# A gated MLP in three groups of 512 rows instead of four of 384, and two pieces of work moved from VectorE to GpSimd

## What was changed

Three things are changed. The MLP has a block of 512 rows (TB), so three groups of four tiles; the normed rows have one buffer instead of two, and the rows of the next group are turned and split during the output product, after its first tile. All twelve gathered tiles have places of their own. The first group has 512 rows, of which three tiles (TE) are gathered after the first six experts and the fourth after the seventh. In the first prefix level VectorE takes 34 columns and GpSimd 14. The sums of squares of the first two pieces of keys are made by GpSimd; the floor that VectorE added in that instruction is added as the bias of the logarithm and in the refinement.

```diff
-    TB = 384
+    TB = 512
-    XN_BANK = (0, 1, 6)
+    XN_BANK = (0, 1, 2)
+    FIXED = 384
+    TR = NT - FIXED // P
+    TE = (NTOK - FIXED - (E - EARLY) * CAP) // P
...
-        XNT = [placed(f"XNT{n}", at, 2, KM, TB) for n, at in enumerate((0, 21504))]
+        XNT = placed("XNT", 0, 2, KM, TB)
...
-    DV = 36
+    DV = 34
...  GpSimd
-                pool.wait_ge(s["rest_prod"], 2 * j + 2)
+                pool.wait_ge(s["rest_done"], 4 * j + 2)
...
                 pool.tensor_tensor(QH[:, rows], A[:, rows], qq[:, rows].unsqueeze(2).broadcast_to([P, PS, 2, D]),
                                    ALU.mult).then_inc(s["q_scaled"], 1)
+                if p < 2:
+                    pool.wait_ge(s["inv_squares"], 2 * p + 2)
+                    pool.tensor_tensor(TMP[:, p, 0], TMP[:, p, 0], TMP[:, p, 1], ALU.add).then_inc(s["inv_summed"], 1)
...
-            fetch_y(0, EARLY * CAP)
+            fetch_y(range(TE), EARLY * CAP)
+            pool.wait_ge(y_stored[EARLY % 2], 16 * MB * (2 + EARLY // 2))
+            fetch_y(range(TE, TO), (EARLY + 1) * CAP)
...
-            fetch_y(1)
-            for g in range(2, NTB):
-                pool.wait_ge(s["xn_turned"], KM * (g - 1))
-                fetch_y(g)
+            fetch_y(range(TO, 2 * TO))
+            pool.wait_ge(s["xn_turned"], KM)
+            fetch_y(range(2 * TO, NT))
...  ScalarE
-                act.activation(TMP[:, p % 2, 1], TMP[:, p % 2, 0], ACT.Ln, scale=2.0 ** LIFT)\
+                act.activation(TMP[:, p % 2, 1], TMP[:, p % 2, 0], ACT.Ln, scale=2.0 ** LIFT,
+                               bias=floor_bias[:, 0:1])\
...
-                    if last and FT - 1 - TO <= f < FT - 1:
-                        sum_squares(f - (FT - 1 - TO))
+                    if last and FT - 1 - TE <= f < FT - 1:
+                        sum_squares(f - (FT - 1 - TE))
                 if last:
+                    for t in range(TE, TO):
+                        sum_squares(t)
                     root(0)
...
-                        if XN_AT - 5 <= f < XN_AT - 2:
-                            sum_squares((g + 1) * TO + f - (XN_AT - 5))
-                        if f == XN_AT - 2:
+                        if XN_AT - TO <= f < XN_AT:
+                            sum_squares((g + 1) * TO + f - (XN_AT - TO))
+                        if f == XN_AT:
                             root(g + 1)
-                        if f == XN_AT:
-                            xn_high(g + 1)
                 h2_high(g * FT2 + FT2 - 1)
+                if g + 1 < NTB:
+                    xn_high(g + 1)
...  VectorE
-                refine(w, u, u, 0.0)
+                refine(w, u, u, FLOOR if p < 2 else 0.0)
...
             finish_piece(0)
             finish_piece(1)
-            inv_sum(0)
             finish_piece(2)
-            inv_sum(1)
             finish_piece(3)
...
                 for t in range(TO):
                     out_evac(g * TO + t)
+                    if g + 1 < NTB and t == 0:
+                        xn_low(g + 1)
...  TensorE
-                    if f == XN_AT and g + 1 < NTB:
-                        turn_xn(g + 1)
...
-                if g + 1 < NTB:
-                    pe.wait_ge(s["xn_split"], (g + 2) * KM)
                 for t in range(TO):
+                    if t == 1 and g + 1 < NTB:
+                        turn_xn(g + 1)
```

More of the change, by code:

```diff
@@ L82, in gated_scan_moe_glu_kernel @@
     XN_AT = 10
-    XN_BANK = (0, 1, 6)
+    XN_BANK = (0, 1, 2)
     NYG = 2 * TO
-    TR = NT - TO
-    NR = NX - TB // C
+    FIXED = 384
+    TR = NT - FIXED // P
+    NR = NX - FIXED // C
     EARLY = 6
-    assert NTOK - TB - (E - EARLY) * CAP >= TB
+    TE = (NTOK - FIXED - (E - EARLY) * CAP) // P
+    assert TE == TO - 1 and NTOK - FIXED - (E - EARLY - 1) * CAP >= TB
     PC = F2 // (E // 2)
@@ L141, in gated_scan_moe_glu_kernel, with h2 @@
         HT = placed("HT", 44544, 2, FT, MW)
-        SO = placed("SO", 27264, FT2, DM, dt=fp32)
-        WO = placed("WO", 2304, 2, FT2, DM)
-        XNT = [placed(f"XNT{n}", at, 2, KM, TB) for n, at in enumerate((0, 21504))]
-        HT2 = placed("HT2", 41472, 2, FT2, TB)
-        HF = placed("HF", 25344, 2, TB, dt=fp32)
+        SO = placed("SO", 27648, FT2, DM, dt=fp32)
+        WO = placed("WO", 3072, 2, FT2, DM)
+        XNT = placed("XNT", 0, 2, KM, TB)
+        HALF2 = FT2 // 2
+        HT2 = [placed(f"HT2_{n}", at, HALF2, 2, TB) for n, at in enumerate((41472, 26112))]
+        HF = placed("HF", 24576, 2, TB, dt=fp32)
+        def h2(f, a):
+            return HT2[f // HALF2][:, f % HALF2, a, :]
         arena = sb("arena", [P, ARENA])
@@ L210, in gated_scan_moe_glu_kernel @@
         more_xt, more_h = region(39168, KM, P), region(39552, FT, P)
[L212 to L215, removed]
+        YG = [region(at + n * DM, DM) for at in (25728, 22528, 49920) for n in range(TO)]
+        SG = region(21504, 2, TB)
+        OS = region(48000, 2, DM)
+        SQ = [region(at, DM) for at in (27264, 47616)]
         ident = sb("ident", [P, P])
@@ L219, in gated_scan_moe_glu_kernel @@
         tiny_bias, lift_bias = sb("tiny_bias", [P, 1]), sb("lift_bias", [P, 1])
+        floor_bias = sb("floor_bias", [P, 1])
         early = sb("early", [P, 1])
@@ L284, in gated_scan_moe_glu_kernel @@
             inv_summed inv_ready
-            a_scaled prefix_prod prefix_done block_end x_put rest_prod rest_done q_scaled q_scaled_last k_half k_scaled inv_squares q_turned q_evac k_turned k_evac k_evac_late
+            a_scaled prefix_prod prefix_done block_end x_put rest_done q_scaled q_scaled_last k_half k_scaled inv_squares q_turned q_evac k_turned k_evac k_evac_late
             ends_ready ends_stored min_ready min_turned safe_ready
@@ L484, in _ @@
                     pool.tensor_tensor(rest[i], x, y[:, :, i:i + 1].broadcast_to([P, NB, 2, D - DV]), ALU.mult)\
-                        .then_inc(s["rest_prod"], 1)
-                pool.wait_ge(s["rest_prod"], 2 * j + 2)
+                        .then_inc(s["rest_done"], 1)
+                pool.wait_ge(s["rest_done"], 4 * j + 2)
                 pool.tensor_tensor(x[:, :, 0], rest[0][:, :, 0], rest[1][:, :, 1], ALU.subtract)\
@@ L490, in _ @@
                     .then_inc(s["rest_done"], 1)
-                pool.wait_ge(s["rest_done"], 2 * j + 2)
+                pool.wait_ge(s["rest_done"], 4 * j + 4)
             for p in range(NPC - 1):
@@ L519, in fetch_x, with fetch_y @@
                         bounds_check=NTOK - 1, oob_is_err=False).then_inc(landed[e % 2][j], 16)
-            def fetch_y(g, rows=E * CAP):
-                for t in range(g * TO, (g + 1) * TO):
+            def fetch_y(tiles, rows=E * CAP):
+                for t in tiles:
                     pool.indirect_dma_start(
-                        out=YG[t % NYG], out_offset=None, in_=y_dram[0:rows],
+                        out=YG[t], out_offset=None, in_=y_dram[0:rows],
                         in_offset=bass.IndirectOffsetOnAxis(ap=order[:, t, 0:1], axis=0),
@@ L821, in sum_squares @@
                     act.wait_ge(s["yg_ssq"], t)
-                act.activation(SQ, YG[t % NYG], ACT.Square, scale=gk[:, t:t + 1],
+                act.activation(SQ[t >= TO], YG[t], ACT.Square, scale=gk[:, t:t + 1],
                                accum_out=ssq[:, t:t + 1]).then_inc(s["yg_ssq"], 1)
@@ L832, in xn_high @@
                     act.wait_ge(s["xn_turned"], g * KM + m + 1)
-                    act.activation(XNT[g % 2][:, 0, m, :], bank[XN_BANK[m]][:, 0:TB], ACT.Copy,
+                    act.activation(XNT[:, 0, m, :], bank[XN_BANK[m]][:, 0:TB], ACT.Copy,
                                    scale=rms_g[:, m:m + 1]).then_inc(s["xn_high"], 1)
@@ L870, in h2_high @@
                 act.wait_ge(s["hf_ready"], n + 1)
-                act.activation(HT2[:, 0, n % FT2, :], HF[:, n % 2, :], ACT.Copy).then_inc(s["h2_high"], 1)
+                act.activation(h2(n % FT2, 0), HF[:, n % 2, :], ACT.Copy).then_inc(s["h2_high"], 1)
             def wo_high(n):
@@ L947, in scale_a @@
                                   both(steps(u)), ALU.mult).then_inc(s["a_scaled"], 1)
+            link(dve.memset(floor_bias[:], FLOOR * 2.0 ** LIFT))
             for p in range(NPC - 1):
@@ L975, in _ @@
                 dve.wait_ge(s["prefix_done"], j * 2 + 2)
-            dve.wait_ge(s["rest_done"], 2 * (JB - 1))
+            dve.wait_ge(s["rest_done"], 4 * (JB - 1))
             def inv_sum(p):
@@ L1343, in root @@
                 for t in range(g * TO, (g + 1) * TO):
-                    dve.tensor_scalar(YG[t % NYG], YG[t % NYG], fac[:, t:t + 1], None, ALU.mult)\
+                    dve.tensor_scalar(YG[t], YG[t], fac[:, t:t + 1], None, ALU.mult)\
                        .then_inc(s["xn_ready"], 1)
@@ L1349, in xn_low @@
                     dve.wait_ge(s["xn_high"], g * KM + m + 1)
-                    dve.scalar_tensor_tensor(out=XNT[g % 2][:, 1, m, :], in0=bank[XN_BANK[m]][:, 0:TB],
```

(16 more changed lines are left out.)

## What the kernel has to compute

```python
scale = np.minimum(mag, 0.999) / (mag + 1e-06)            # mag = |a_re + i a_im|
for t in range(S):                                        # S = 768, per head, D = 48
    S_re, S_im = ar * S_re - ai * S_im + k_t v_t^T, ar * S_im + ai * S_re
    y[:, :, t] = np.einsum('bhd,bhde->bhe', q[:, :, t], S_re)
...
h = np.maximum(np.einsum('ecd,edf->ecf', disp, w1), 0.0)  # 8 experts, 384 -> 1024 -> 384
y = np.einsum('ecf,efd->ecd', h, w2)
...
xn = x / rms * rms_g                                      # 1536 rows of 384
silu = (xn @ w_gate) * sigmoid(xn @ w_gate)               # 384 -> 1536
out = (silu * (xn @ w_val)) @ w_out                       # 1536 -> 384
```

## The kernel as it stood

| what | value |
|---|---|
| median of three runs | 604.69 us |
| profiled execution, its own time | 604.29 us |
| span of the profile | 602.5 us |
| TensorE busy | 511.0 us (85%) |
| VectorE busy | 380.9 us (63%) |
| ScalarE busy | 268.6 us (45%) |
| GpSimd busy | 100.4 us (17%) |
| gate and value products of the MLP, 432 + 432 matmuls of 384 columns | mean 335 and 334 ns each |
| output product of the MLP, 432 matmuls of 384 columns | mean 334 ns each |
| chain that ended last | TensorE 71%, VectorE 21%, DMA 4% |

### Its profile

One profiled execution on the slowest core, in us unless ns is written; L12 is line 12 of the kernel. 1 busy time (PEld: TensorE's weight loads), 2 busy tenths in 40 slices (PEclk: granted clock), 3 DMA queues, 4 the chain that ended last, 5 costly groups with the idle time before them and its releaser, 6 DMA issues.

```text
span 602.5 us, 10048 instructions
## 1 busy us (share of the span) xinstructions
PE 511.0 (85%) x3888; PEld 496.4 (82%) x3888; DVE 380.9 (63%) x723; ACT 268.6 (45%) x526; POOL 100.4 (17%) x108
## 2 busy tenths in 40 slices
PE   0009945367999958999999999999999999999998
PEld 0009935356899937999999999999999999999997
DVE  4999999995888675888988775633135123502320
ACT  4935354494333444665776674551136014502320
POOL 2009364001000013117710020411100100010000
PEclk9999996689999967999999999999999999999999
DMA  8991000236966147777998645201000000000001
GB/s 317 350 199 39 1 1 0 82 146 180 244 135 148 52 128 256 244 240 195 278 340 258 236 155 182 79 5 49 28 1 0 14 27 0 1 27 14 1 1 39
DMA packets 63293, 70.73 MB, mean 117 GB/s; under 512 B 34976, under 2 KB 52768, under 8 KB 62736
## 3 DMA queue, kind: packets, MB, share of 16 engines
q1 hardware_dynamic: 57392, 59.87, 34.2%
q0 software_dynamic: 2880, 7.30, 4.1%
q10 hardware_dynamic: 2976, 2.96, 1.4%
HBM read 55.89 MB, written 14.22 MB: 116 GB/s over the span
## 4 chain that ended last, share of the span: by engine, by line
PE 71%; DVE 21%; DMA 4%; issue 3%; ACT 1%; SPq 0%; DVEq 0%; POOL 0%; POOLq 0%
PE twin L1701 30%; PE pair L1791 12%; PE twin L1745 11%; PE bank L1701 5%; DVE arena L925 2%; DVE arena L1021 2%; DVE arena L924 2%; DVE pair L1023 2%; DVE arena L1005 2%; PE bank L1568 1%; DVE arena L946 1%; PE twin L1587 1%; DMA arena<-in_a_im_dram 1%; DVE pair L970 1%; DVE arena L968 1%
## 5 line engine op out<-in xcount | busy, mean ns | idle before, releaser
L1446 DVE TENSOR_TENSOR HF<-arena,twin 128x384 f32<-128x384 f32 x48 | 26.6, 554 | 91.1 <-PE twin L1701 86.7
L884 ACT ACTIVATE arena<-twin 128x384 f32<-128x384 f32 x48 | 23.6, 492 | 134.6 <-PE twin L1701 134.5
L1701 PE MATMUL twin<-XNT,WG 128*128 128x384 f32 x432 | 82.9, 335 | 0.0
L1701 PE MATMUL twin<-XNT,WV 128*128 128x384 f32 x432 | 82.6, 334 | 0.0
L1701 PEld LDWEIGHTS twin<-XNT,WV 128*128 128x128 f32 x432 | 75.6, 188 | 0.0
L1791 PE MATMUL pair<-WO,HT 128*128 128x384 f32 x432 | 75.5, 334 | 0.0
L1701 PEld LDWEIGHTS twin<-XNT,WG 128*128 128x128 f32 x432 | 75.4, 188 | 0.1
L1791 PEld LDWEIGHTS pair<-WO,HT 128*128 128x128 f32 x432 | 74.9, 188 | 0.0
L1745 PE MATMUL twin<-W,HT 128*128 128x384 f32 (+1 forms) x384 | 69.2, 338 | 0.0
L1745 PEld LDWEIGHTS twin<-W,HT 128*128 128x128 f32 (+1 forms) x384 | 66.3, 181 | 0.2
L1493 PE MATMUL bank<-ident,arena 96*104 96x96 f32 x64 | 13.8, 371 | 44.4 <-DMA arena<-in_moe_w_gate_dram 43.5
(11 more groups left out here) (221 smaller groups left out, 952.6 us busy)
## 6 DMA issues: line engine op xcount, KB each, us to landing
S<-in_moe_w_dram SPq DMA_DIRECT2D x32, 768.0 KB, 7.0
kh_scratch<-arena SPq DMA_DIRECT2D x4, 1152.0 KB, 4.2
arena<-kh_scratch SPq DMA_DIRECT2D x6, 576.0 KB, 5.6
arena<-decay_scratch SPq DMA_DIRECT2D x14, 192.0 KB, 5.8
arena<-in_a_re_dram SPq DMA_DIRECT2D x4, 576.0 KB, 7.3
arena<-in_a_im_dram SPq DMA_DIRECT2D x4, 576.0 KB, 8.5
arena<-in_q_dram SPq DMA_DIRECT2D x4, 576.0 KB, 13.5
arena<-in_k_dram SPq DMA_DIRECT2D x4, 576.0 KB, 17.0
```

The costliest lines, as they stand in the source:

```text
L884: act.activation(SG[:, f % 2, :], bank[2 + f % 2][:, 0:TB], ACT.Silu)\
L1446: dve.tensor_tensor(HF[:, f % 2, :], SG[:, f % 2, :], bank[4 + f % 2][:, 0:TB], ALU.mult)\
L1701: last = pe.matmul(to, l, r, start=(n == 0), stop=(n == len(steps) - 1))
```

## Forecast, written ahead of the run

The prediction took VectorE to bound the kernel up to about 139 us and TensorE from 231 us on. Its terms, -3.2 (prefix) - 2.3 (matmuls) + 1.3 (MLP entry), gave -4.2 us: 600.5 us, range 598.3 to 602.8.

## Timing with the edit

Faster: a run takes 1.0% less time than it did.

The kernel takes 598.19 us (median of 4 runs, 597.65 to 599.03), against 604.36 us (4 runs, one more than in the table of the time before) for the kernel before: a ratio of 0.9896, with a 95% interval of 0.9874 to 0.9917. By this ratio it is 6.3 us less (5.0 to 7.6). The prediction was 600.5 us, with a range of 598.3 to 602.8.

What follows compares the result with a forecast made beforehand.

Steps and rivals of the forecast that it cites:

- the prefix: VectorE's work ahead of the experts: two sums moved and fewer first-level columns, together 3.2 us saved.
- wider matmuls: MLP gate and value products: 648 matmuls of 512 columns for 864 of 384, 149.7 to 147.4 us, 2.3 us saved.
- the way into the MLP: Entry into the MLP: fourth tile adds a sum of squares, a scaling and wider splits; no slack, 1.3 us new wait.
- the likeliest case: Whole kernel: faster by over 0.5%, chance 0.68.
- what moving two sums to GpSimd does: Prefix: two sums of 1.36 us leave VectorE, counted as 2.5 us; GpSimd has time between its query products.
- the columns: First prefix level: VectorE loses 1.05 us over seven steps, GpSimd takes back some, 0.7 us is left.
- the turning: MLP: turning now stands in the output product, with splitting hidden behind two tiles; no size given.
- The line through the experts' 240 columns: Matmul times of 240 columns (112 ns) and 384 (173.3 ns), extended to 512 columns: 227 to 228 ns.
- The way to the other side: Last expert: fourth tile's late gather stalls ScalarE, VectorE and TensorE, takes all back with 1 us more, about 605.5 us.

## Review

### Why the prediction was wrong in size

The forecast was 4.2 us less: 3.2 us from the prefix, 2.3 us from wider matmuls, and 1.3 us lost on the way into the MLP. The measured change is 6.3 us less (598.19 us; ratio 0.9896, 0.9874 to 0.9917). The direction and the likeliest case (faster by over 0.5%) held; the time fell 0.1 us below the range of 598.3 to 602.8. By the medians of the two halves, each run alone, 1.4 us of the 2.1 that were missing lie with the prefix changes (4.6 us where 3.2 were forecast) and 0.7 us with the MLP (1.7 us where 2.3 less 1.3, that is 1.0, was forecast).

**The main cause of the outcome.** Three gains add up. The largest is that VectorE's prefix chain is 3.2 to 3.4 us shorter by the start of the refinement of the first keys; the MLP needs 216 matmuls fewer and one group fewer, worth 1.7 us by itself (0.9 to 2.5, and 2.3 us in its profile); and GpSimd starts the first gather of the expert rows 1.0 us after the indices are written in place of 3.3 us, worth 1.4 us (0.6 to 2.2). The prefix changes alone gave 4.6 us (3.6 to 5.6), which is the 3.2 and the 1.4, and the MLP alone 1.7 us: together the 6.3 us.

**The step that failed: what moving two sums to GpSimd does.** The prediction said that GpSimd has the time for them and priced them as 2.5 us off VectorE. That price was right: the refinement of the first keys starts 3.2 us earlier in all (103.28 against 106.50 us), 2.5 us of it from the two sums and 0.9 us from the columns, less 0.2 us by which the inputs landed later. (For the columns it had 0.7 us, as GpSimd was to end its share at 67.9 us, behind VectorE at 67.6; GpSimd ended at 67.58 and VectorE at 67.92.) What it left out, and so put at nothing, is that GpSimd has two more instructions with their waits ahead of its first gather. With the sums put back on VectorE, and all else as after the change, the kernel lost 3.4 us (1.7 to 5.1), and its gather started 3.3 us behind its indices again. Two added instructions of one column each, in the kernel before, with no work moved, brought the first gather from 3.3 to 1.0 us behind its indices and the kernel from 603.96 to 602.82 us (ratio 0.9977, 0.9964 to 0.9990). Placed some 30 us earlier they did the same. All eight kernels that were profiled (before, after and the six of the experiments) sort by this alone: with two more instructions in GpSimd's stream the gather waits for the indices and starts 1.0 us behind them, without them it starts 3.3 to 3.4 us behind them and nothing that the profile shows releases it. In the middle of that gap of the kernel before, between 221 and 223.5 us, lies one instruction transfer that the kernel with the added instructions doesn't have there, and three more come just ahead of the late gather, which in that kernel come behind it. That GpSimd waited for a load of its own instructions fits all of this; the profile doesn't say for which engine a transfer is. So it is shown that two more instructions in GpSimd's stream bring the gather forward, and the load as the reason is inferred.

The Trainium skill's page "Runtime: NRT & Kernel Launch" says under "Instruction fetch mechanics" that an engine's sequencer fetches the next block while it runs the current one, and that the cost is mostly hidden. If the wait was such a load, 2.3 us were not hidden here, though GpSimd had been idle for 80 us ahead of it.

**Of the 2.3 us only a part reaches the end.** In the profile after, the gather starts 4.6 us earlier than before (219.47 against 224.05), but TensorE turns its rows 5.0 us after that start, where it took 3.4 us before, and the first expert's first product starts only 3.3 us earlier (229.67 against 232.95). The stretch from 219 to 234 us, before and then after (length; busy time of PE, PEld, DVE, ACT, POOL; granted TensorE clock, DMA share, GB/s):

```profile
219.00:234.00 15.00, 9.93 (x58) 7.04 (x57) 8.05 (x26) 4.10 (x10) 6.71 (x6) 0.55 0.43 123
```

```profile
219.00:234.00 15.00, 12.23 (x74) 10.04 (x75) 8.83 (x23) 4.31 (x12) 6.44 (x6) 0.64 0.70 224
```

The DMA share is 0.70 against 0.43. A fuller queue is a possible reason for the later landing, but not a sufficient one: with each gate and value matmul in two halves, which is the same kernel up to there, the share is 0.78, and yet the rows were turned 4.0 us after the gather's start (222.38 against 218.42). That kernel also came from this turning to the first expert's product in 3.9 us (to 226.27), where the profile after took 5.2 us; the granted clock from the gather to that product was 0.66 there and 0.50 after, the lower level all the way. So this stretch differs by over 2 us between executions of the same instructions, and what sets the landing and the level was not found.

**The step that was too dear: the way into the MLP.** Counted were 1.3 us of new wait, because the fourth tile adds a sum of squares and a scaling and there was no slack. From the first expert's first product to the first MLP product the profile after takes 139.3 us (229.67 to 368.93), before 138.6 us (232.95 to 371.50): 0.7 us, of which 0.3 us are the turning of the fourth tile (0.33 us for each tile). The new wait itself is small: TensorE was idle for 0.28 us until VectorE's last split. The fourth sum of squares cost nothing: it ended at 360.97 us, while VectorE was still at the expert's last low parts until 361.02; it stood in time that ScalarE had spare. Its gather, too, was in time. The sequence after it has the longer splits and one more scaling: from VectorE's take-up of the sums to the first MLP product it takes 7.9 us (361.00 to 368.93), before 7.4 (364.13 to 371.50), and this did show.

**The step that was left out of the MLP: the turning.** The prediction said that it now stands in the output product and gave it no price. Three stretches of 1.10 us before became two of 1.31 us, 0.7 us less (3.30 against 2.62 us).

**The step that held: the products.** 864 matmuls of 384 columns at 173.3 to 173.6 ns took 149.9 us; 648 of 512 columns, 228.1 ns each in the first group and 226.9 in the others, took 147.3 us. That is 2.6 us less where 2.3 were forecast. The line through the experts' 240 columns (112 ns) was slightly too steep; one column in each cycle of the granted 2.4 GHz and some 13 ns per matmul fit 256 columns (120.0 ns), 384 and 512. With each matmul cut into two of 256 columns the kernel took 606.07 us, 8.1 us more: the fixed part is real (of a matmul together with the load of its weights), and it is the larger part of the MLP's gain, ahead of the turning's 0.7 us.

The Trainium skill's page "VectorE: DVE Perf Modes", under "The TRN2 errata — SBUF-src ops pay a fixed extra latency per instruction", gives a matmul of 512 columns as 518 cycles, 216 ns. The trace has 226.9 ns here, and the trace decides; by the page's form, 6 cycles per matmul, an estimate of the saving would be 216 x 2.5 ns = 0.5 us, a fifth of what was measured.

**The way to the other side did not come.** It was that the fourth tile's gather lands several us late and stalls three engines; it was issued at 355.77 us, and ScalarE used it at 360.23 with no wait.

**What stays open.** The MLP's own gain is 2.3 us in its profile and 1.7 us (0.9 to 2.5) in the medians; that of the two added instructions is 2.5 us by the spans (602.5 to 600.0) and 1.4 us in the medians. The profiled executions were among the faster ones of these kernels (601.38 us of 600.74 to 604.86 for the MLP alone). Which stage moved in the other executions isn't known, as only one of each has a trace. How much a single trace can be off, two of them show: the kernel after the change and the one with halved matmuls have the same instructions up to the first product of the MLP, and reach it at 368.93 and 365.61 us. So the worth of the early gather rests on the medians, and not on where a trace has the first expert.

### What to carry to other kernels

A wait that ends with no releaser in the profile, on an engine that was idle long before it, is a place to try: put an instruction or two ahead of it, before any work is moved, and see whether it goes. That it went is shown here for one gather of one kernel. When an instruction moves to another engine, look at what that engine does much later as well; here some 1.4 of the 4.6 us that the prefix changes gave lay 130 us behind them. Fewer and wider matmuls save a fixed time each, which the distance from one to the next shows at two sizes on the same clock and their own duration doesn't.

### What the runs showed of the hardware that was not expected

**GpSimd's product takes longer while VectorE adds from two operands in SBUF.** Before, VectorE's two sums of squares ran at the start of GpSimd's second and third query product; with the sums moved the same products are 1.1 us shorter. GpSimd's three query products before, and then after:

```profile
75.20 5.08 POOL L497 TENSOR_TENSOR arena<-arena 128x2304 f32<-128x2304 f32 x1 [9.59 <-DVE arena L1027]
84.81 6.18 POOL L497 TENSOR_TENSOR arena<-arena 128x2304 f32<-128x2304 f32 x1 [4.53 <-DVE arena L1027]
95.71 6.19 POOL L497 TENSOR_TENSOR arena<-arena 128x2304 f32<-128x2304 f32 x1 [4.72 <-DVE arena L1027]
```

```profile
74.52 5.07 POOL L504 TENSOR_TENSOR arena<-arena 128x2304 f32<-128x2304 f32 x1 [6.94 <-DVE arena L1042]
84.12 5.08 POOL L504 TENSOR_TENSOR arena<-arena 128x2304 f32<-128x2304 f32 x1 [1.95 <-DVE arena L1042]
93.76 5.08 POOL L504 TENSOR_TENSOR arena<-arena 128x2304 f32<-128x2304 f32 x1 [1.95 <-DVE arena L1042]
```

With the sums back on VectorE they took 6.18 us again. So the two sums (2.64 and 2.66 us) cost GpSimd 3.1 us net and not 5.3. The Trainium skill's "GPSIMD Engine Reference" has the SBUF interfaces of the two engines shared, with contention when a VectorE instruction has two SBUF inputs ("1. Specifications"); the trace agrees.

**TensorE at the lower clock level when the last keys are turned.** From 134.5 to 141 us the granted clock was 1.00 in the kernel before and 0.50 after, that is the lower of its two levels, 1.2 GHz, for all of it. The stretch before and then after (columns as above):

```profile
134.50:141.00 6.50, 3.70 (x33) 3.26 (x32) 5.22 (x5) 5.23 (x11) 1.30 (x5) 1.00 0.35 139
```

```profile
134.50:141.00 6.50, 5.36 (x24) 4.70 (x24) 3.01 (x4) 2.49 (x5) 1.60 (x7) 0.50 0.44 181
```

The 24 turns take 5.37 us in the chain after (135.12 to 140.49) and 2.8 us before (138.35 to 141.17). With the prefix changes alone the stretch has 0.74, and 0.74 too with the two added instructions alone, where VectorE has the times of before. From the start of the refinement to the indices it takes 114.2 us before (106.50 to 220.74), 114.6 with the prefix changes alone (103.09 to 217.64) and 115.2 after (103.28 to 218.48). So about 1.0 us of the 3.2 was lost in this one execution on the way to the indices. In both kernels TensorE had been idle for 2.7 to 2.8 us ahead of the turns; why the level differs was not found.
